# A fused attention, expert and mixing kernel: a short slot path for the first unit of tokens, one-hots on VectorE alone, fewer warming transpositions

## The chip, the cores and the metric

The kernel runs on one core of one Trainium2 chip. Its time is the device time of one execution in microseconds (us), and the median of several executions counts. The engines are TensorE (PE in the rows; PEld is its weight load), VectorE (DVE), ScalarE (ACT), GpSimd (POOL) and SyncE (SP, which here only issues transfers).

## What is computed

Two sequences of 768 tokens go through three stages. First a linear attention with decay, 8 heads of 64 dimensions, which gives x with 1536 rows of 512. Then a layer of 8 experts with one expert per token:

```python
fresh_e = int(np.argmax(logits[b, s]))
if s == 0 or local_gate[b, s] < 0.5:
    e = fresh_e
else:
    e = prev_e if prev_e >= 0 else fresh_e
h = np.maximum(x[b, s] @ w1[e], 0.0)
out[b, s] = p[e] * (h @ w2[e])
```

A token thus keeps the expert of the token in front of it unless its gate opens. Last comes a mixing layer over neighbouring tokens with three products and a sigmoid.

## The kernel before, in words

**Attention.** Tokens are worked through in NT = 12 tiles of 128. TensorE forms scores, states and x; each finished tile of x is copied to `keep` (L476), stored to x_dram (L480), and its logits are copied by `logits_copy` (L697).

**Routing.** Behind the last tile VectorE finds each token's expert by a chain of small dependent operations (L723 to L754); `link` makes each wait for the one in front. TensorE helps in between: it transposes the code (L1015), spreads the running maximum (L1017, L1018) and counts places (L1022 to L1025). Each token gets a `row` (0 to 127), a `col` (which column of the slot table) and a `value` (which token it is).

**Slot table.** The table `slots` has 128 rows and COLS = 96 columns; its columns 2j and 2j+1 hold the 256 token numbers of one unit of work. It is the product of two one-hots, summed over the 12 tiles: `slot_row` (128 columns per tile, by row) and `slot_col` (96 columns per tile, by col, times value). VectorE builds col_hit and slot_row for six tiles at a time (L757, L759), GpSimd multiplies col_hit by value into slot_col (L420), TensorE forms 12 products (L1031), and VectorE takes the table out of PSUM (L762). Behind this in VectorE's queue stand the plan of units (L764 to L777, `plan_done`) and the gate weights (L780 to L785, `num_done`).

**The first unit.** GpSimd fetches the tokens of columns 0 and 1 from x_dram by two indirect transfers into x_tok (`fetch`, L423 to L426). TensorE transposes them (`x_unit_transposes(0)`, L1049), ScalarE copies them to xh (L499), VectorE subtracts for xl (L790), and then the unit's products begin (L1038 to L1040). Each product is done as three, from high and low parts. Units follow one another, expert by expert; the weights of later experts are loaded by SP when wl is free (L322), and split by ScalarE (L508) and VectorE (L806) in their queues behind the unit's xh and xl.

**Warming.** `keep_warm(n)` (L928) issues n transpositions of the identity into a spare bank. They stand in TensorE's queue in front of the code (10, L1013), in front of the counts (8, L1020), in front of the slot products (12, L1026) and in front of the first unit's transpositions (30, L1079).

Each engine works through its queue in order, and order between engines is by semaphores: a wait holds back all that stands behind it on that engine. Nothing rearranges this at run time.

Of the kernel before, what the change touches and what calls it, by code (L numbers as in the profile page):

```python
# [25 lines left out]
ALU = mybir.AluOpType  # L26
# [3 lines left out]
F16 = mybir.dt.float16  # L30
BF16 = mybir.dt.bfloat16
I32 = mybir.dt.int32
U32 = mybir.dt.uint32
AX_X = mybir.AxisListType.X
P = 128


def mixer_kernel(nc, qk, kv, lam2, w_gl, w1, w2, mu, w_k, w_v, w_r, out):
    B, S, D = out.shape
# [4 lines left out]
    NC = S // P  # L44
    NT = B * NC
# [18 lines left out]
    with ctx:  # L64
        def sb(name, shape, dt=F32):
            return ctx.enter_context(nc.sbuf_tensor(name, shape, dt))
# [31 lines left out]
        def lay(at, end, *wanted):  # L98

            got = []  # L100
            for w in wanted:
                tensor, at = placed((at + 31) // 32 * 32, *w)
                got.append(tensor)
            assert at <= end, (at, end)
            return got
# [40 lines left out]
        cand, placed_in, shifted = lay(TEMP + 7168, REST, *[(n, [P, NT, E]) for n in ("cand", "placed_in", "shifted")])  # L146
        slot_row, col_hit, slot_col = lay(PART1, RAW, ("slot_row", [P, NT, P], F16), *[(n, [P, NT, COLS], F16) for n in ("col_hit", "slot_col")])
        slots, same, iota_tok, iota_unit, behind_unit, unit_e, unit_start = lay(
# [32 lines left out]
        value = sb("value", [P, NT])  # L181
        x_slots = sb("x_slots", [P, 2], U32)
        y_slots = sb("y_slots", [P, 2], U32)
        cnti = sb("cnti", [1, E], I32)
# [18 lines left out]
                 " iotas_done dve_step code_done code_ps run_done run_ps onehot_done upto_done place_ps exp_in exp_done"  # L203
                 " row_done value_done slot_row_done col_hit_done slot_col_done slots_ps slots_done x_slots_done y_slots_done num_done"
                 " plan_done raw_in raw_late half_done part_h part_l first_l"
# [153 lines left out]
        def _(pool):  # L359
# [53 lines left out]

            def per_token(x, b):
                return x[:, b * NC:(b + 1) * NC].unsqueeze(2).to_broadcast([P, NC, COLS])

            pool.wait_ge(s["value_done"], 1)
            for b in range(B):
                pool.wait_ge(s["col_hit_done"], b + 1)
                pool.tensor_tensor(slot_col[:, b * NC:(b + 1) * NC, :], col_hit[:, b * NC:(b + 1) * NC, :], per_token(value, b),  # L420
                                   ALU.mult).then_inc(s["slot_col_done"], 1)

            def fetch(rows):  # L423
                for a in range(2):
                    pool.indirect_dma_start(out=x_tok[a], out_offset=None, in_=x_dram[:, :],
                                            in_offset=bass.IndirectOffsetOnAxis(ap=rows[:, a:a + 1], axis=0)).then_inc(x_in[a], 16)  # L426

            pool.wait_ge(s["x_stored"], 16 * NT)
            for x in y_out:
                pool.wait_ge(x, 16)  # L430
            pool.wait_ge(s["slots_done"], 1)
            fetch(slots)
            pool.wait_ge(s["plan_done"], 1)
# [198 lines left out]
        def _(dve):  # L632
# [68 lines left out]
            for t in range(NT):  # L701
# [8 lines left out]
                if t > 0:  # L710
                    logits_copy(t - 1)
            logits_copy(NT - 1)
            dve.wait_ge(s["mu_in"], 16)
            dve.tensor_scalar(omu_sb[:, :, :], mu_sb[:, :, :], -1.0, 1.0, ALU.mult, ALU.add).then_inc(s["omu_done"], 1)


            dve.memset(tile_max[:, 0:1], 0.0)
            link(dve.memset(tcum[:, 0:1], 0.0))
            dve.wait_ge(s["logits_done"], FIRST + NT)
            dve.wait_ge(s["zeros_done"], 2)  # L720
# [34 lines left out]

            for b in range(B):
                dve.tensor_tensor(col_hit[:, b * NC:(b + 1) * NC, :], iota_row[:, 0:COLS].unsqueeze(1).to_broadcast([P, NC, COLS]),  # L757
                                  col[:, b * NC:(b + 1) * NC].unsqueeze(2).to_broadcast([P, NC, COLS]), ALU.is_equal).then_inc(s["col_hit_done"], 1)
                dve.tensor_tensor(slot_row[:, b * NC:(b + 1) * NC, :], iota_row[:, :].unsqueeze(1).to_broadcast([P, NC, P]),  # L759
                                  row[:, b * NC:(b + 1) * NC].unsqueeze(2).to_broadcast([P, NC, P]), ALU.is_equal).then_inc(s["slot_row_done"], 1)  # L760
            dve.wait_ge(s["slots_ps"], 1)
# [162 lines left out]
        def _(pe):  # L924
# [87 lines left out]
            pe.wait_ge(s["keep_done"], FIRST + NT)  # L1012
            keep_warm(10, psO)  # L1013
            pe.wait_ge(s["code_done"], 1)
# [10 lines left out]
            pe.matmul(psK[:, 0:E], lhsT=ones[:, :], rhs=upto[:, NT - 1:E * NT:NT], start=True, stop=True).then_inc(s["place_ps"], 1)  # L1025
            keep_warm(12, psO)  # L1026
            for n in range(NT):
                if n % NC == 0:
                    pe.wait_ge(s["slot_row_done"], n // NC + 1)
                    pe.wait_ge(s["slot_col_done"], n // NC + 1)  # L1030
                mm = pe.matmul(psS0[:, 0:COLS], lhsT=slot_row[:, n, :], rhs=slot_col[:, n, :], start=(n == 0), stop=(n == NT - 1))  # L1031
# [46 lines left out]

            keep_warm(30, psO)  # L1079
            x_unit_transposes(0)  # L1080
# [135 lines left out]
```

## Time and profile before

| | us |
|---|---|
| median of 3 runs | 474.72 |
| lowest and highest run | 472.32 and 477.49 |
| span of the profiled execution | 471.9 |
| TensorE busy in it | 443.7 (94%) |
| VectorE busy | 263.5 (56%) |
| ScalarE busy | 193.6 (41%) |
| GpSimd busy | 94.7 (20%) |

The profile is of one execution, and its span is a little below the lowest run. Times in rows count from the start of the span. The attention stage fills the first 76 us, routing and slots those from 76 to 97, the units those to 284, and the mixing layer the rest.

### The profile page before, as it was taken

What the parts mean: (1) busy time and instruction counts of PE and PEld (TensorE: products, weight loads), DVE (VectorE), ACT (ScalarE), POOL (GpSimd) and SP (SyncE); (2) the same over time, 40 slices, a digit from 0 to 9 for tenths busy, and PEclk for the clock granted to TensorE, in tenths of its full rate; (3) what the DMA queues carried; (4) which work ended last, traced back from release to release, by engine and by line L of the source; (5) the groups of instructions that cost most, each with busy time, mean ns of one, the idle gap of its engine ahead of it and who ended that gap; (6) DMA issues with size and microseconds to landing.
All of it is one profiled execution on the core that took longest, in us unless ns stands there. A gap on an engine that the chain in (4) does not pass through costs nothing.

```text
span 471.9 us, 8162 instructions
## 1 busy us (share of the span) xinstructions
PE 443.7 (94%) x2895; PEld 399.7 (85%) x2896; DVE 263.5 (56%) x421; ACT 193.6 (41%) x306; POOL 94.7 (20%) x102
## 2 busy tenths in 40 slices
PE   6799998579999999999999992899999999999997
PEld 6798897578989898989898981798899889889985
DVE  2776895673747474748383835885154454615401
ACT  1134332063636363635353532786245344624400
POOL 2535760421414141414141410000000000000000
PEclk9899999799999999999999997899999999999999
DMA  6999973153565756565658404400100010010001
GB/s 214 408 401 341 344 303 113 45 174 142 187 264 174 281 188 267 186 258 186 259 189 344 156 22 144 146 1 0 46 24 0 22 44 0 0 44 22 1 22 44
DMA packets 28476, 70.88 MB, mean 150 GB/s; under 512 B 3170, under 2 KB 4194, under 8 KB 28452
## 3 DMA queue, kind: packets, MB, share of 16 engines
q1 hardware_dynamic: 22946, 57.95, 33.8%
q0 software_dynamic: 2816, 9.18, 5.2%
q10 hardware_dynamic: 2690, 3.44, 2.0%
q8 instruction: 15, 0.25, 0.2%
q14 instruction: 9, 0.07, 0.1%
HBM read 59.79 MB, written 10.76 MB: 150 GB/s over the span
## 4 chain that ended last, share of the span: by engine, by line
PE 90%; DMA 4%; DVE 2%; issue 1%; POOL 1%; SPq 1%; ACT 0%; DVEq 0%; POOLq 0%; ACTq 0%
PE bank L1038 24%; PE bank L1040 24%; PE bank L1039 24%; PE bank L967 3%; PE bank L943 2%; PE bank L956 2%; PE bank L977 2%; PE bank L985 2%; PE bank L1049 2%; PE bank L931 2%; DMA keep<-y_dram 1%; PE bank L992 1%; DMA decay<-powers_dram 1%; POOL slot_col L420 1%; DMA powers_dram<-pw 1%
## 5 line engine op out<-in xcount | busy, mean ns | idle before, releaser
L1038 PE MATMUL bank<-xh,wh 128*128 128x256 f32 x256 | 72.6, 284 | 2.4 <-DVE xl L790 2.4
L806 DVE TENSOR_TENSOR wl<-raw,wh 128x1024 fp32r<-128x1024 f32 x64 | 73.4, 1219 | 1.6 <-ACT wh L508 1.6
L1040 PE MATMUL bank<-xh,wl 128*128 128x256 f32 x256 | 72.6, 283 | 0.0
L1039 PE MATMUL bank<-xl,wh 128*128 128x256 f32 x256 | 72.6, 283 | 0.0
L508 ACT ACTIVATE wh<-raw 128x1024 fp32r<-128x1024 f32 x64 | 61.7, 1052 | 1.5 <-issue 1.4
L1038 PEld LDWEIGHTS bank<-xh,wh 128*128 128x128 f32 x256 | 49.2, 192 | 3.0 <-DVE xl L790 2.7
L1038 PE MATMUL bank<-wh,hh 128*128 128x512 f32 x128 | 50.7, 396 | 0.0
L1039 PE MATMUL bank<-wl,hh 128*128 128x512 f32 x128 | 50.0, 391 | 0.0
L1040 PE MATMUL bank<-wh,hl 128*128 128x512 f32 x128 | 50.0, 390 | 0.0
L1039 PEld LDWEIGHTS bank<-xl,wh 128*128 128x128 f32 x256 | 49.2, 192 | 0.3
L1040 PEld LDWEIGHTS bank<-xh,wl 128*128 128x128 f32 x256 | 49.2, 192 | 0.0
L801 DVE COPY y_sb<-bank 128x512 f32<-128x512 f32 x16 | 11.1, 692 | 65.9 <-PE bank L1040 65.9
L1038 PE MATMUL bank<-xkh,wh 128*128 128x384 f32 x128 | 43.1, 337 | 1.1 <-DVE xkl L868 1.1
L1040 PE MATMUL bank<-xkh,wl 128*128 128x384 f32 x128 | 42.9, 335 | 0.0
L1039 PE MATMUL bank<-xkl,wh 128*128 128x384 f32 x128 | 42.9, 335 | 0.0
L451 POOL DMA_INDIRECT y_dram<-y_sb,y_slots x16 | 16.9, 1058 | 127.1 <-DVE y_sb L801 127.1
L504 ACT ACTIVATE hh<-bank 128x512 fp32r<-128x512 f32 x32 | 19.1, 597 | 53.2 <-PE bank L1040 52.4
L1038 PE MATMUL bank<-wh,kkh 128*128 128x512 f32 x96 | 37.4, 390 | 0.0
L1039 PE MATMUL bank<-wl,kkh 128*128 128x512 f32 x96 | 37.4, 390 | 0.0
L1040 PE MATMUL bank<-wh,kkl 128*128 128x512 f32 x96 | 37.4, 390 | 0.0
L876 DVE TENSOR_TENSOR kk<-kk 128x384 f32<-128x384 f32 x32 | 17.7, 558 | 31.2 <-ACT kk L584 31.2
L499 ACT ACTIVATE xh<-bank 128x512 fp32r<-128x512 f32 x18 | 9.8, 595 | 59.1 <-PE bank L1049 59.1
(161 smaller groups left out, 842.9 us busy)
## 6 DMA issues: line engine op xcount, KB each, us to landing
raw<-in_w_dram SPq DMA_DIRECT2D x64, 512.0 KB, 6.3
qk_sb<-in_qk_dram SPq DMA_DIRECT2D x12, 512.0 KB, 6.7
kv_sb<-in_kv_dram SPq DMA_DIRECT2D x12, 512.0 KB, 5.6
x_dram<-keep ACTq DMA_DIRECT2D x12, 256.0 KB, 5.8
keep<-y_dram SPq DMA_DIRECT2D x12, 256.0 KB, 5.8
out_dram<-o_sb SPq DMA_DIRECT2D x12, 256.0 KB, 2.0
raw<-in_w_k_dram SPq DMA_DIRECT2D x4, 512.0 KB, 10.0
raw<-in_w_v_dram SPq DMA_DIRECT2D x4, 512.0 KB, 7.5
```

The costliest lines, as they stand in the source:

```text
L451: pool.indirect_dma_start(out=y_dram[:, :], out_offset=bass.IndirectOffsetOnAxis(ap=y_slots[:, a:a + 1], axis=0), in_=y_sb[a], in_offset=N ...
L499: act.activation(xh[:, :, a * P:(a + 1) * P], by(psT[a][:, :], KD), ACT.Copy).then_inc(s["xh_done"], 1)
L504: act.activation(hh[:, 2 * f:2 * f + 2, :], by(psH[f][:, :], 2), ACT.Relu).then_inc(s["hh_done"], 1)
L508: act.activation(parts[1 - p][0][:, c, :], raw[:, c, :], ACT.Copy).then_inc(s["part_h"], 1)
L801: dve.tensor_copy(y_sb[a], psY[a][:, :]).then_inc(s["y_done"], 1)
L806: dve.tensor_tensor(parts[1 - p][1][:, c, :], raw[:, c, :], parts[1 - p][0][:, c, :].bitcast(F32), ALU.subtract).then_inc(s["part_l"], 1)
L876: dve.tensor_tensor(kk[f % KK], kk[f % KK], kk[f % KK], ALU.mult).then_inc(s["kk_done"], 1)
L931: pe.transpose(spare[:, 0:P], ident[:, :], ident[:, :])
L967: mm = pe.matmul(psO[DH * a:DH * (a + 1), pair * P:(pair + 1) * P], lhsT=kv_sb[t % RING][:, 1, h * DH:(h + 1) * DH], rhs=AT[t % 2][:, a, p ...
L1038: pe.matmul(ps, lhsT=a_high, rhs=b_high, start=start, stop=False)
L1039: pe.matmul(ps, lhsT=a_high, rhs=b_low, start=False, stop=False)
L1040: return pe.matmul(ps, lhsT=a_low, rhs=b_high, start=False, stop=stop)
```

## The change

Two columns of the slot table, those of the first unit, get a one-hot (`early_hit`), a product with value (`early_col`) and 12 matmuls of their own, and VectorE takes them into `early_slots`, from which GpSimd fetches the first unit's tokens; the full table follows. The matmuls of both wait for tiles in groups (three and four). `slot_row` and `slot_col` are built tile by tile by VectorE with tensor_scalar, the second with two operations at once, and GpSimd's products are gone. The first four tiles of slot_col stand in VectorE's queue in front of early_slots, the other eight behind it. The last logits_copy moves behind two memsets and the omu operation. Warming goes from 10 to 5 in front of the code, and from 30 to 14 in front of the first unit's transpositions. col_hit is dropped.

```diff
--- before.py
+++ after.py
@@ -144,7 +144,8 @@
         wr_parts = [x.rearrange("p (c o) n -> p c (o n)", o=2) for x in (wrh, wrl)]
 
         cand, placed_in, shifted = lay(TEMP + 7168, REST, *[(n, [P, NT, E]) for n in ("cand", "placed_in", "shifted")])
-        slot_row, col_hit, slot_col = lay(PART1, RAW, ("slot_row", [P, NT, P], F16), *[(n, [P, NT, COLS], F16) for n in ("col_hit", "slot_col")])
+        slot_row, slot_col, early_hit, early_col = lay(
+            PART1, RAW, ("slot_row", [P, NT, P], F16), ("slot_col", [P, NT, COLS], F16), *[(n, [P, NT, 2], F16) for n in ("early_hit", "early_col")])
         slots, same, iota_tok, iota_unit, behind_unit, unit_e, unit_start = lay(
             TEMP + 16384, REST, ("slots", [P, COLS], U32), ("same", [P, E * NT]), ("iota_tok", [P, NT, E]), ("iota_unit", [1, UNITS_MAX + 1]),
             ("behind_unit", [1, UNITS_MAX + 1, E]), ("unit_e", [1, UNITS_MAX + 1]), ("unit_start", [1, UNITS_MAX + 1]))
@@ -180,6 +181,7 @@
         colbase = sb("colbase", [P, NT])
         value = sb("value", [P, NT])
         x_slots = sb("x_slots", [P, 2], U32)
+        early_slots = sb("early_slots", [P, 2], U32)
         y_slots = sb("y_slots", [P, 2], U32)
         cnti = sb("cnti", [1, E], I32)
         cnt = sb("cnt", [1, E])
@@ -201,7 +203,7 @@
                  " mu_in omu_done qs_done scores_ps AT_done kdec_done update_ps"
                  " dstate_done state_done o_ps keep_done xT_done x_ps x_stored logits_ps logits_done"
                  " iotas_done dve_step code_done code_ps run_done run_ps onehot_done upto_done place_ps exp_in exp_done"
-                 " row_done value_done slot_row_done col_hit_done slot_col_done slots_ps slots_done x_slots_done y_slots_done num_done"
+                 " row_done value_done slot_row_done early_col_done slot_col_done early_slots_ps early_slots_done slots_ps slots_done x_slots_done y_slots_done num_done"
                  " plan_done raw_in raw_late half_done part_h part_l first_l"
                  " x_ps_done xh_done xl_done h_ps hh_done hl_done y_ps y_done"
                  " wr_in wrh_done wrl_done yw_dve yw_act yT_ps yT_dve yT_act edge_done prev_done mixed_done mixh_done mixl_done"
@@ -411,15 +413,6 @@
                 if t - 3 in range(CH):
                     first_low(t - 3)
 
-            def per_token(x, b):
-                return x[:, b * NC:(b + 1) * NC].unsqueeze(2).to_broadcast([P, NC, COLS])
-
-            pool.wait_ge(s["value_done"], 1)
-            for b in range(B):
-                pool.wait_ge(s["col_hit_done"], b + 1)
-                pool.tensor_tensor(slot_col[:, b * NC:(b + 1) * NC, :], col_hit[:, b * NC:(b + 1) * NC, :], per_token(value, b),
-                                   ALU.mult).then_inc(s["slot_col_done"], 1)
-
             def fetch(rows):
                 for a in range(2):
                     pool.indirect_dma_start(out=x_tok[a], out_offset=None, in_=x_dram[:, :],
@@ -428,8 +421,9 @@
             pool.wait_ge(s["x_stored"], 16 * NT)
             for x in y_out:
                 pool.wait_ge(x, 16)
+            pool.wait_ge(s["early_slots_done"], 1)
+            fetch(early_slots)
             pool.wait_ge(s["slots_done"], 1)
-            fetch(slots)
             pool.wait_ge(s["plan_done"], 1)
             total = all_units(pool)
             with pool.Fori(0, total) as u:
@@ -709,13 +703,11 @@
                     scale_q(t + 1)
                 if t > 0:
                     logits_copy(t - 1)
-            logits_copy(NT - 1)
             dve.wait_ge(s["mu_in"], 16)
             dve.tensor_scalar(omu_sb[:, :, :], mu_sb[:, :, :], -1.0, 1.0, ALU.mult, ALU.add).then_inc(s["omu_done"], 1)
-
-
             dve.memset(tile_max[:, 0:1], 0.0)
             link(dve.memset(tcum[:, 0:1], 0.0))
+            logits_copy(NT - 1)
             dve.wait_ge(s["logits_done"], FIRST + NT)
             dve.wait_ge(s["zeros_done"], 2)
             dve.wait_ge(s["iotas_done"], 13)
@@ -753,11 +745,24 @@
             dve.wait_ge(s["row_done"], 1)
             dve.tensor_tensor(value[:, :], back[:, :], row[:, :], ALU.subtract).then_inc(s["value_done"], 1)
 
-            for b in range(B):
-                dve.tensor_tensor(col_hit[:, b * NC:(b + 1) * NC, :], iota_row[:, 0:COLS].unsqueeze(1).to_broadcast([P, NC, COLS]),
-                                  col[:, b * NC:(b + 1) * NC].unsqueeze(2).to_broadcast([P, NC, COLS]), ALU.is_equal).then_inc(s["col_hit_done"], 1)
-                dve.tensor_tensor(slot_row[:, b * NC:(b + 1) * NC, :], iota_row[:, :].unsqueeze(1).to_broadcast([P, NC, P]),
-                                  row[:, b * NC:(b + 1) * NC].unsqueeze(2).to_broadcast([P, NC, P]), ALU.is_equal).then_inc(s["slot_row_done"], 1)
+
+            link(dve.tensor_tensor(early_hit[:, :, :], iota_row[:, 0:2].unsqueeze(1).to_broadcast([P, NT, 2]),
+                                   col[:, :].unsqueeze(2).to_broadcast([P, NT, 2]), ALU.is_equal))
+            dve.wait_ge(s["value_done"], 1)
+            dve.tensor_tensor(early_col[:, :, :], early_hit[:, :, :], value[:, :].unsqueeze(2).to_broadcast([P, NT, 2]),
+                              ALU.mult).then_inc(s["early_col_done"], 1)
+            for n in range(NT):
+                dve.tensor_scalar(slot_row[:, n, :], iota_row[:, :], row[:, n:n + 1], None, ALU.is_equal).then_inc(s["slot_row_done"], 1)
+
+            def columns(tiles):
+                for n in tiles:
+                    dve.tensor_scalar(slot_col[:, n, :], iota_row[:, 0:COLS], col[:, n:n + 1], value[:, n:n + 1],
+                                      ALU.is_equal, ALU.mult).then_inc(s["slot_col_done"], 1)
+
+            columns(range(0, 4))
+            dve.wait_ge(s["early_slots_ps"], 1)
+            dve.tensor_scalar(early_slots[:, :], psS1[:, 0:2], behind[:, 0:1], None, ALU.add).then_inc(s["early_slots_done"], 1)
+            columns(range(4, NT))
             dve.wait_ge(s["slots_ps"], 1)
             dve.tensor_scalar(slots[:, :], psS0[:, 0:COLS], behind[:, 0:1], None, ALU.add).then_inc(s["slots_done"], 1)
 
@@ -1010,7 +1015,7 @@
             x_transposes(NT - 1)
 
             pe.wait_ge(s["keep_done"], FIRST + NT)
-            keep_warm(10, psO)
+            keep_warm(5, psO)
             pe.wait_ge(s["code_done"], 1)
             pe.transpose(psX[0:NT, 0:P], code[:, :], ident[:, :]).then_inc(s["code_ps"], 1)
             pe.wait_ge(s["run_done"], 1)
@@ -1024,10 +1029,15 @@
             pe.matmul(psQ[:, 0:E * NT], lhsT=ones[:, :], rhs=upto[:, :], start=False, stop=True).then_inc(s["place_ps"], 1)
             pe.matmul(psK[:, 0:E], lhsT=ones[:, :], rhs=upto[:, NT - 1:E * NT:NT], start=True, stop=True).then_inc(s["place_ps"], 1)
             keep_warm(12, psO)
+            pe.wait_ge(s["early_col_done"], 1)
             for n in range(NT):
-                if n % NC == 0:
-                    pe.wait_ge(s["slot_row_done"], n // NC + 1)
-                    pe.wait_ge(s["slot_col_done"], n // NC + 1)
+                if n % 3 == 0:
+                    pe.wait_ge(s["slot_row_done"], n + 3)
+                mm = pe.matmul(psS1[:, 0:2], lhsT=slot_row[:, n, :], rhs=early_col[:, n, :], start=(n == 0), stop=(n == NT - 1))
+            mm.then_inc(s["early_slots_ps"], 1)
+            for n in range(NT):
+                if n % 4 == 0:
+                    pe.wait_ge(s["slot_col_done"], n + 4)
                 mm = pe.matmul(psS0[:, 0:COLS], lhsT=slot_row[:, n, :], rhs=slot_col[:, n, :], start=(n == 0), stop=(n == NT - 1))
             mm.then_inc(s["slots_ps"], 1)
 
@@ -1076,7 +1086,7 @@
                 x_unit_transposes(u + 1)
                 y_products(u, p, 1)
 
-            keep_warm(30, psO)
+            keep_warm(14, psO)
             x_unit_transposes(0)
             pe.wait_ge(s["plan_done"], 1)
             with pe.Fori(0, E // UNROLL) as ep:
```

## Rows read from the trace of the kernel before

**Rows 1.** The page, chain that ended last, shares by engine
```profile
PE 90%; DMA 4%; DVE 2%; issue 1%; POOL 1%; SPq 1%; ACT 0%; DVEq 0%; POOLq 0%; ACTq 0%
```

**Rows 2.** Chain in order of time, routing stage: start us, us, what
```profile
77.18 1.31 PE bank L931 x10
...
85.84 1.81 POOL slot_col L420
...
87.78 0.64 PE bank L1031 x6
88.42 5.87 PE bank L931 x30
...
97.61 0.38 PE bank L1038
```

**Rows 3.** Timeline of VectorE: start us, us, line, operation, tiles, [idle before <-releaser]
```profile
77.59 0.17 DVE L731 TENSOR_TENSOR code<-code,fresh 128x12 f32<-128x12 f32 x1
...
82.43 0.17 DVE L754 TENSOR_TENSOR value<-back,row 128x12 f32<-128x12 f32 x1
82.52 0.75 DVE L757 TENSOR_TENSOR col_hit<-iota_row,col 128x576 f16<-128x576 f16 x1
...
88.45 0.32 DVE L762 TENSOR_SCALAR slots<-bank,behind 128x96 uint32<-128x96 f32 x1 [1.83 <-PE bank L1031]
88.69 0.14 DVE L764 TENSOR_SCALAR cnti<-bank 1x8 int32<-1x8 f32 x1
...
92.60 0.17 DVE L785 TENSOR_TENSOR num<-num,den 128x12 f32<-128x12 f32 x1
95.55 1.29 DVE L790 TENSOR_TENSOR xl<-bank,xh 128x512 fp32r<-128x512 f32 x2 [2.77 <-ACT xh L499]
```

**Rows 4.** Timelines of TensorE and GpSimd in the same stage
```profile
78.33 0.27 PE L1015 MATMUL bank<-ident,code 128*12 128x128 f32 x1
85.29 0.41 PE L1031 MATMUL bank<-slot_col,slot_row 128*128 128x96 f16 x6 [2.77 <-POOL slot_col L420]
89.64 1.07 POOL L425 DMA_INDIRECT x_tok<-x_dram,slots  x1 [2.01 <-DVE slots L762]
91.02 0.97 POOL L425 DMA_INDIRECT x_tok<-x_dram,slots  x1 [0.30 <-issue]
94.12 1.05 PE L1049 MATMUL bank<-ident,x_tok 128*128 128x128 f32 x8
```

**Rows 5.** Tile x_tok: landings, first unit, then whole kernel; GpSimd's x_slots (ns min/median/max)
```profile
DMA to landing us min/median/max: 3.4/3.4/3.4
...
DMA to landing us min/median/max: 3.4/6.8/7.9
...
L439 POOL COPY x_slots<-slots x8: 185/1058/1069, 95.3 to 264.3; 128x2 uint32 x8
```

**Rows 6.** Stretches: us, TensorE busy (instructions), granted clock, DMA share, GB/s
```profile
14.20:18.40 4.20, 4.20 (x34) 0.60 1.02 408
82.50:86.70 4.20, 0.43 (x7) 1.00 0.00 0
86.70:93.50 6.80, 5.72 (x31) 0.50 0.24 62
95.10:97.60 2.50, 0.07 (x1) 1.00 0.01 3
288.00:298.30 10.30, 4.97 (x21) 0.51 0.84 273
```

**Rows 7.** Prices on VectorE: one group by line (mean ns), then a timeline
```profile
L746 DVE TENSOR_TENSOR placed_in<-bank,onehot 128x96 f32<-128x96 f32 x1 | 0.3, 259 | 0.3 <-PE bank L1025 0.3
...
294.46 0.49 DVE L851 TENSOR_SCALAR keep<-keep,num 128x512 f32<-128x512 f32 x1 [1.99 <-DMA keep<-y_dram]
294.87 0.69 DVE L855 COPY yT<-bank 128x512 f32<-128x512 f32 x1
```

## The prediction

> **What bounds the kernel now.** The chain that ended last is read first: 90% of the span is TensorE [rows 1], so an edit pays only where it lets TensorE start its dense work sooner, or costs where it leaves TensorE slower. Then the same chain in order of time around the routing stage [rows 2]. The reader is to see four links there: ten warming transpositions (L931) that end in front of the transposition of the routing code; the second GpSimd product for slot_col, 1.81 us; the last six slot products; and thirty warming transpositions, 5.87 us, behind which the first unit's tokens are transposed. The unit's first real product begins at 97.61. From there TensorE has work without a long pause until the y stage, and every loader, cast and store behind it waits for that work, so a shift of the 97.61 is worth its own size at the end.
>
> The thirty warming transpositions are the last releaser in that chain, but not the only one. The timeline [rows 4] and the landings [rows 5] show what ran beneath: GpSimd issues the two token fetches at 89.64 and 91.02, and each lands 3.4 us after its issue, at 93.04 and 94.42. The transpositions of x_tok run from 94.12 as eight in a row, the second four from about 94.6. Taking away warming alone would therefore gain only about 0.2 us: the second fetch is late next. The quantity to follow is the issue of the fetches.
>
> **Head of the stage.** Warming falls from ten to five in front of the code transposition (L1015). Ten ran from 77.18 to 78.33 [rows 2, 4], 0.115 each at the 2.4 GHz level; five end at 77.76. The code itself is finished at 77.59 + 0.17 = 77.76 [rows 3], and the moved logits_copy takes two memsets and a small operation (about 0.1 us) out from in front of it, so it isn't later. Gain 0.57 us, and all that follows up to `value` shifts by it: value's start goes from 82.43 to 81.86, the next VectorE start from 82.52 to 81.95.
>
> **Early columns.** early_hit and early_col are two dependent VectorE operations of 24 columns. The nearest row is value, 0.17 for 12 columns, with about 0.2 from one dependent start to the next; two of them put the first slot_row tile at 81.95 + 0.21 + 0.10 = 82.26. They cost 0.3 us that before did not have.
>
> **Tile operations.** slot_row becomes 12 tensor_scalar of 128 columns, slot_col 12 of 96 columns; the two col_hit and the two GpSimd products vanish. The trace has tensor_scalar with a per-partition scalar from a tile in two places. L762, 96 columns out of PSUM, took 0.32 where a tensor_tensor of the same size, L746, took 0.259: 0.06 us for the scalar. The next operation starts 0.24 after it [rows 3]; a column costs 1.03 ns (col_hit with 576 columns took 0.75, value with 12 took 0.17), so that is 0.10 of columns and 0.14 fixed. L851, 512 columns from SBUF to SBUF, lets the next start after 0.41 [rows 7]: less 0.14 that is 0.27, half of 512 x 1.03 ns. So this operation runs at two columns per 1.03 ns from SBUF. By that rate a slot_row tile costs 0.14 + 0.067 = 0.207 and a slot_col tile 0.19, with 0.03 more for half of a second scalar: 0.22. Bounds: fixed cost alone, 0.14 each; no fast rate, 0.27, and for slot_col with a whole second scalar 0.30. I take 0.207 and 0.22, as L851 is the same operation with the same operand places. The Trainium skill, page "VectorE: DVE Perf Modes", section "The perf-mode tier table", gives 16-bit tensor_scalar four columns per cycle; its half, two for 32-bit, agrees with L851, and no run here shows the four. By it a tile would cost about 0.17 and the forecast would be some 0.5 us lower (an estimate from that page).
>
> slot_row: 12 x 0.207 = 2.48, ends at 84.74. TensorE follows in groups of three; its last three end some 0.4 later (six at full clock took 0.41 [rows 4]), at 85.2, under the cover of columns(0..4), 4 x 0.22 = 0.88, which VectorE has queued in front of early_slots. They end at 85.62; without them early_slots would come 0.4 us sooner. early_slots, two columns out of PSUM, 0.2: done at 85.85, where slots were done at 88.45 + 0.32 = 88.77. The fetch's start thus moves by 2.9 us (0.57 of it from the head), with bounds 4.1 (0.14 each) and 1.8 (0.27 and 0.30).
>
> **Fetches.** GpSimd started 0.87 after slots [rows 3, 4] and 1.38 between the two; the x stores for which it also waits come from the attention stage before. What is new is that VectorE runs the other eight slot_col tiles, to 87.6, beside the issue. The rows bound what that can cost: the whole kernel's fetches land after 3.4 at the least and 6.8 in the median, and GpSimd's copy of x_slots takes 0.185 at the least and 1.058 in the median [rows 5], the long ones beside VectorE's streaming of weights. Here only 0.9 us of the eight tiles lie behind the first issue; I take 0.3, bounds 0 and 1.75 (GpSimd held to the end of the tiles). The Trainium skill, page "SBUF — State Buffer", section "SBUF: two separate sides", speaks against the change: GpSimd can't write descriptors while VectorE holds the shared port in a two-port mode, which tensor_scalar uses. The long copies in [rows 5] agree in kind; by the full rule the fetch would be held to 87.6.
>
> Sum: the second fetch lands at 85.85 + 0.87 + 0.3 + 1.38 + 3.4 = 91.8; its transpositions start then and not at 94.6: 2.8 us. The chain behind gets 0.2 shorter, as in the old one xl of the first half (95.55) stood in front of that of the second half, and now the halves come 1.4 apart. Gain 3.0 us.
>
> **What lies beside.** Slot products: slot_col ends at 87.6, TensorE at about 88.2. Fourteen warming transpositions: at 1.2 GHz 5.87/30 = 0.196 each, 2.7 us, to 90.9; at 2.4 GHz 1.6. Both end before the second landing, so they cost nothing; thirty would end at 94.1 and cost 2.3, so the cut is what the early fetch needs. VectorE: from slots_ps to num took 88.42 to 92.77, 4.35 us, all queued in front of xl; now it ends at 92.55, just when xl of the first half wants to start. That cover is gone if slot_col gets slower by 0.5 us. POOL's and ACT's next work (x_slots, weights) waits for xl or x_ps_done and moves along; SP's next load waits for wl and does too.
>
> **The clock.** [rows 6]: with 0.43 us of matmuls between 82.5 and 86.7 the granted clock went to 0.5 (1.2 GHz); it came back to 2.4 GHz at 93.5, after TensorE had been at work without a break from 87.78, 5.7 us. From 14.2 to 18.4 its mean is 0.6 and TensorE was busy all the time: some 3.4 us at 0.5, and it came back at the end, after 4.2 us of work. A pause of 2.5 us at 95.1 did not lower it. In the new order TensorE is sparse from 81.95 to 87.6 (24 small matmuls), so it falls as before; then it works from 87.6 to about 92.6, 4.8 us with a short gap, and pauses until about 94.6, less than the pause that lowered nothing. 4.8 us lies between the 4.2 and the 5.7 after which it rose, so whether the first unit starts at 2.4 GHz is nearly open. I take that it does, since the small matmuls in front add to the work.
>
> **Rivals.**
> B: the unit starts at 1.2 GHz for 3.4 to 6 us (stretches at that level lasted 3.4, 6.8 and 10.2 us in this trace). A microsecond of it loses 1 - 0.115/0.196 = 0.41, so 1.4 to 2.5, and 0.35 on the transpositions: gain 0.7, 474.0 us.
> C: GpSimd is held to the end of the tiles (the rule of the SBUF page): 1.45 more than taken, gain 1.5, 473.2 us. For it speak the 6.8 us landings; against it that those stood beside far longer VectorE work.
> D, slower: the same clock as in B, but low for as long as at 288 to 298.3 [rows 6], 10 us: 4.1 + 0.35 - 3.0 = +1.5, 476.2 us. It decides from 2.65/0.41 = 6.5 us at 1.2 GHz behind the first product. Against it: TensorE was busy for only half of those 10.3 us, while the first unit's products follow one another without a gap.
> E: the tiles cost their fixed 0.14 and GpSimd is not held: gain 4.1 + 0.2 + 0.2 = 4.5, 470.2 us.
> F: the tiles run at 0.27 and 0.30: slots come at 89.8, num at 94.2, and VectorE's queue is the bound: first product at 96.3, gain 1.3, 473.4 us.
>
> **How the numbers follow.** The sum is made against the profiled execution, span 471.9, which becomes 468.9. The three runs' median, 474.7, is 2.8 above that span (the runs go from 472.3 to 477.5); I take the difference over to the median: 474.7 - 3.0 = 471.7. Chances: this case 0.42, B 0.22, C 0.10, D 0.12, E 0.08, F 0.06. The range reaches from a little below E to a little short of D with the runs' own spread: 469.3 to 475.9. One per cent is 4.7 us, about what a measurement of this kernel can tell from no change. Only E, with some spread of the runs, gets beyond it: faster 0.13; slower only from the worst of D: 0.07; within 1% 0.80.
>
> **What would show it.** slot_row tiles 0.2 us apart; early_slots done near 85.9 and the first x_tok fetch near 87; second landing near 91.8; the first product of the first unit near 94.6 with a granted clock of 1.0. A clock of 0.5 there is B or D by its length; fetches starting over 1.5 us behind early_slots are C; VectorE busy with num when xh is finished is F. The forecast is wrong if the stage behind 97.61 doesn't shift as a whole.

## The result

The changed kernel takes 472.26 us against 476.38 before (medians of 17 runs each); the ratio is 0.9923, with a 95% interval of 0.9896 to 0.995. That is 3.7 us or 0.8% faster, between 2.4 and 5.0; the medians themselves lie 4.1 apart. The forecast was 3.0 us faster, 471.7 from a median of three runs of 474.7, and within one per cent.

The profiled executions differ by less: spans of 470.3 after and 471.9 before. To see why, the span is cut at three marks that both kernels have: the last copy to keep, the first product of the first unit, and the last copy to y_sb. The marks stand in the timelines of before and after:

```profile
76.53 0.60 ACT L476 ACTIVATE keep<-bank 128x512 f32<-128x512 f32 x1 [0.79 <-PE bank L992]
...
97.61 0.38 PE L1038 MATMUL bank<-xh,wh 128*128 128x256 f32 x1 [2.45 <-DVE xl L790]
...
284.54 0.69 DVE L801 COPY y_sb<-bank 128x512 f32<-128x512 f32 x1 [3.99 <-PE bank L1040]
```

```profile
77.79 0.60 ACT L470 ACTIVATE keep<-bank 128x512 f32<-128x512 f32 x1 [0.79 <-PE bank L997]
...
95.31 0.57 PE L1048 MATMUL bank<-xh,wh 128*128 128x256 f32 x1 [2.45 <-DVE xl L795]
...
283.48 0.69 DVE L806 COPY y_sb<-bank 128x512 f32<-128x512 f32 x1 [3.99 <-PE bank L1050]
```

| stage, us | before | after | difference |
|---|---|---|---|
| to the last copy to keep | 76.53 | 77.79 | +1.26 |
| from there to the first product | 21.08 | 17.52 | -3.56 |
| from the first product to the last y copy | 186.93 | 188.17 | +1.24 |
| from there to the end | 187.36 | 186.82 | -0.54 |

The change touches nothing in front of the last copies; the 1.26 is this execution's (in the second profile of the changed kernel, below, the copy starts at 76.68). The -0.54 of the last row is in large part of that kind too: in the second pair of profiles it is -0.2. What the change does stands in the two middle rows: 3.56 us won in front of the first product, 1.24 given back behind it.

The timeline of the stage after (start us, us; it stands beside [rows 3, 4]) shows the win:

```profile
83.13 0.17 DVE L746 TENSOR_TENSOR value<-back,row 128x12 f32<-128x12 f32 x1
...
83.53 2.04 DVE L755 TENSOR_SCALAR slot_row<-iota_row,row 128x128 f16<-128x128 f16 x12
...
85.47 0.95 DVE L759 TENSOR_SCALAR slot_col<-iota_row,col,value 128x96 f16<-128x96 f16 x4
...
86.33 0.22 DVE L764 TENSOR_SCALAR early_slots<-bank,behind 128x2 uint32<-128x2 f32 x1
86.46 2.03 DVE L759 TENSOR_SCALAR slot_col<-iota_row,col,value 128x96 f16<-128x96 f16 x8
...
87.42 1.07 POOL L418 DMA_INDIRECT x_tok<-x_dram,early_slots  x1 [16.01 <-DVE early_slots L764]
...
88.80 0.97 POOL L418 DMA_INDIRECT x_tok<-x_dram,early_slots  x1 [0.30 <-issue]
...
91.60 1.27 PE L1059 MATMUL bank<-ident,x_tok 128*128 128x128 f32 x8
...
93.33 0.17 DVE L790 TENSOR_TENSOR num<-num,den 128x12 f32<-128x12 f32 x1
93.41 1.28 DVE L795 TENSOR_TENSOR xl<-bank,xh 128x512 fp32r<-128x512 f32 x2
```

Counted from the last copy to keep, value starts at 5.34 in place of 5.90, and the second fetch is issued at 11.01 in place of 14.49. The fetches land as before:

```profile
DMA to landing us min/median/max: 3.3/3.3/3.4
```

The stretches after (us, TensorE busy, granted clock; they stand beside [rows 6]) show what is given back. The granted clock is a share of full speed, 1.0 being 2.4 GHz and 0.5 being 1.2 GHz:

```profile
87.90:91.30 3.40, 2.76 (x16) 0.50 0.49 125
91.30:92.90 1.60, 1.55 (x12) 0.99 0.15 61
92.90:94.70 1.80, 0.00 (x0) 1.00 0.01 5
94.70:98.20 3.50, 2.89 (x13) 0.51 0.19 40
```

The clock is back at 2.4 GHz from 91.3, TensorE finishes its transpositions, pauses from 92.9 to 95.3, and in the pause the clock falls again. The first 2.9 us of products run at 1.2 GHz, where a product of 256 columns starts 0.21 behind the last and not 0.12.

### The profile page after: what moved, and what is told of

Same layout as the page of the kernel before. It is cut to its first block, busy times and chain, and to the rows that moved or that the text cites. A ratio compares the mean times of both kernels' runs of the same rounds, so it can differ in the third digit from the quotient of the medians.

```text
span 470.3 us, 8165 instructions
## 1 busy us (share of the span) xinstructions
PE 443.5 (94%) x2886; PEld 398.2 (85%) x2887; DVE 264.0 (56%) x444; ACT 193.5 (41%) x306; POOL 90.4 (19%) x100
## 4 chain that ended last, share of the span: by engine, by line
PE 89%; DVE 4%; DMA 4%; issue 1%; SPq 0%; ACT 0%; POOL 0%; DVEq 0%; POOLq 0%; ACTq 0%
PE bank L1048 25%; PE bank L1050 25%; PE bank L1049 24%; PE bank L972 3%; PE bank L961 3%; PE bank L948 2%; PE bank L982 2%; PE bank L990 2%; PE bank L1059 1%; PE bank L997 1%; DMA keep<-y_dram 1%; DMA decay<-powers_dram 1%; DMA powers_dram<-pw 1%; DMA y_dram<-y_sb,y_slots 1%; DVE slot_col L759 1%
```

## The experiments

Ratios are to the kernel before, timed on the same chip beside each kernel. The medians come from several sessions, in which the kernel before stood between 474.5 and 476.4, so kernels are compared by their ratios. "Fetch" is the start of the second fetch, "product" the start of the first product, both counted from the last copy to keep; "unit" is the third row of the table. Theory: the earlier fetch carries the win, the clock in the first unit takes part of it. Rivals: shorter warming, or one-hots on VectorE, carry it.

| kernel | median us | ratio and interval | fetch | product | unit |
|---|---|---|---|---|---|
| before | 476.38 | 1 | 14.49 | 21.08 | 186.93 |
| changed | 472.26 | 0.9923 (0.9896 to 0.995) | 11.01 | 17.52 | 188.17 |
| no short path | 474.55 | 0.9987 (0.996 to 1.0014) | 13.32 | 19.99 | 188.65 |
| short path, old one-hots | 474.29 | 0.9998 (0.9966 to 1.003) | 10.77 | 20.82 | 188.32 |
| head alone | 473.62 | 0.9979 (0.9951 to 1.0008) | 15.33 | 21.80 | 186.91 |
| changed, warming 30 | 471.47 | 0.9921 (0.9886 to 0.9955) | 11.03 | 18.43 | 186.93 |
| changed, 18 behind | 472.03 | 0.9929 (0.9898 to 0.996) | 12.40 | 20.28 | 186.93 |
| before, 18 behind | 474.64 | 0.9988 (0.9958 to 1.0018) | 14.48 | 21.63 | 186.91 |
| changed, num later | 471.14 | 0.9885 (0.9821 to 0.9948) | 12.41 | 19.03 | 186.90 |
| four edits (e_best) | 469.75 | 0.9876 (0.9827 to 0.9924) | 10.69 | 17.23 | 186.92 |
| the same without the 12 (e_best2) | 472.27 | 0.9945 (0.992 to 0.9971) | 10.68 | 17.30 | 188.34 |
| changed, second profile | 471.63 | 0.9931 (0.9904 to 0.9959) | 11.03 | 17.54 | 188.33 |
| before, second profile | 474.21 | 1.0001 (0.9967 to 1.0035) | 14.49 | 21.07 | 186.90 |

**No short path.** The table's first two columns again serve the first unit. Shown is GpSimd's part; the one-hot, the matmuls and the copy of the short path are left out too:

```diff
-            pool.wait_ge(s["early_slots_done"], 1)
-            fetch(early_slots)
             pool.wait_ge(s["slots_done"], 1)
+            fetch(slots)
```

> The changed kernel without the short slot path: early_hit, early_col, their 12 matmuls and early_slots are left out, the first unit's tokens are fetched from the full table; tile-by-tile one-hots and warming 5 and 14 stay. Stages are measured from the start of the last copy to keep (76.53 before, 77.79 after) to the first product: 21.1 us before, 17.5 after. Theory (the short path carries most of it): slots are done about 0.4 us sooner than in the changed kernel, but the fetches start 2.4 us later; first product 19.6 us behind the keep copy, time about 1.5 us under the kernel before (ratio 0.997). Rival (the one-hots on VectorE and the shorter warming carry it, the short path adds nothing): 17.5 us, ratio 0.992 as for the changed kernel.

Timelines of VectorE, GpSimd and TensorE, and a stretch of the first unit (as above):

```profile
88.15 0.32 DVE L760 TENSOR_SCALAR slots<-bank,behind 128x96 uint32<-128x96 f32 x1 [0.59 <-PE bank L1029]
90.71 0.97 POOL L418 DMA_INDIRECT x_tok<-x_dram,slots  x1 [0.30 <-issue]
...
97.38 0.57 PE L1036 MATMUL bank<-xh,wh 128*128 128x256 f32 x1 [2.13 <-DVE xl L788]
97.40:101.30 3.90, 3.90 (x18) 0.50 0.61 151
```

The product comes 19.99 behind the last keep copy, close to the 19.6 expected and 2.5 behind the changed kernel. The one-hots on VectorE and the head bring 1.1 us to the product, the short path 2.5. The first 3.9 us of products run at 1.2 GHz, the unit loses 1.7 by it, and nothing is left in the time.

**Short path with the old one-hots.** VectorE's wide tensor_tensor and GpSimd's products stay; the products stand behind the fetches. GpSimd's part of the edit, against the changed kernel:

```diff
             pool.wait_ge(s["early_slots_done"], 1)
             fetch(early_slots)
+            pool.wait_ge(s["value_done"], 1)
+            for b in range(B):
+                pool.wait_ge(s["col_hit_done"], b + 1)
+                pool.tensor_tensor(slot_col[:, b * NC:(b + 1) * NC, :], col_hit[:, b * NC:(b + 1) * NC, :], per_token(value, b),
+                                   ALU.mult).then_inc(s["slot_col_done"], 1)
```

> The kernel before with the head of the change, warming 14 and the short slot path, but the one-hots as before: slot_row by two wide tensor_tensor of VectorE, col_hit behind early_slots, and slot_col by GpSimd, whose two products stand behind its fetches. Theory (the short path pays only when GpSimd is rid of the products): early_slots come 2.9 us behind value in place of 3.4, so the fetch starts sooner than in the changed kernel, 9.1 us behind the last keep copy in place of 9.6; but the full table waits for GpSimd's fetches and then 3.6 us of products, the plan of units comes some 10.5 us behind early_slots, and the first product follows it: about 20.4 us behind the last keep copy in place of 17.5; ratio 0.997 to 1.000. Rival (the short path alone carries the gain, and moving the products to VectorE adds nothing): 17.0 to 17.5 us, ratio 0.992.

As the theory had it. Timelines of GpSimd, VectorE and TensorE of this kernel:

```profile
85.69 1.41 POOL L420 DMA_INDIRECT x_tok<-x_dram,early_slots  x1 [15.44 <-DVE early_slots L767]
...
88.39 2.26 POOL L431 TENSOR_TENSOR slot_col<-col_hit,value 128x576 f16<-128x576 f16 x2
...
91.47 0.32 DVE L772 TENSOR_SCALAR slots<-bank,behind 128x96 uint32<-128x96 f32 x1 [5.32 <-PE bank L1047]
94.16 0.15 DVE L787 TENSOR_SCALAR unit_col<-unit_e 1x15 int32<-1x15 f32 x1
95.71 1.28 DVE L800 TENSOR_TENSOR xl<-bank,xh 128x512 fp32r<-128x512 f32 x2
...
97.45 0.58 PE L1054 MATMUL bank<-xh,wh 128*128 128x256 f32 x1 [2.39 <-DVE xl L800]
```

The tokens are asked for sooner than in the changed kernel, but the table waits for GpSimd, the plan (unit_col) ends at 94.31, and the product begins 3.1 us behind it. The unit also loses 1.4 (188.32): TensorE pauses from 95.1, and the clock is at 0.5 when the product begins. So the parts belong together: the short path pays only if the full table does not get much later, since the plan comes from behind it. Here GpSimd's products make the table late.

**The head alone.**

> The kernel before with the head of the change alone: five warming transpositions in place of ten in front of the code, and logits_copy moved. Theory: the code's transposition starts 0.57 us sooner and all behind it moves along: first product 20.5 us behind the last keep copy in place of 21.1; ratio 0.9988. Rival (the warming kept the clock up): the granted clock falls in front of 82 us, and the stretch gets longer than 21.1; ratio over 1.0.

The time, 0.9979, can't be told from the 0.9988 expected, nor from no change. Its profile met an execution in which the clock was at 0.5 from 77.3 to 84.1; it fell in the 0.7 us in which TensorE waits for the last keep copy, 0.3 us before the warming began:

```profile
77.30:84.10 6.80, 6.00 (x29) 0.50 0.17 63
```

The routing stage then takes longer (fetch 15.33). The same happened in three profiles of kernels made from the changed one ("18 behind", "num later" and the one with long operations below): their first fetch is issued at 11.0 and not at 9.6. As the clock fell in front of the warming, five in place of ten can't be what let it fall in this execution; but it fell in four of the nine profiles with five and in none of the three with ten, and what decides it, the runs don't show. The head's 0.56 us is read from value in the changed kernel.

**Warming 30 again.**

```diff
-            keep_warm(14, psO)
+            keep_warm(30, psO)
             x_unit_transposes(0)
```

> The changed kernel with 30 warming transpositions in front of the first unit's transpositions again, as before the change. Theory (the early fetch needs the shorter warming): the transpositions wait for the end of the warming, 1.8 us later at 2.4 GHz and 3.1 at 1.2 GHz than with 14; from the last keep copy to the first product 19 to 20 us in place of 17.5, but the first unit at 2.4 GHz, 186.9 in place of 188.2. Together 0.5 to 1.5 us over the changed kernel, ratio to the kernel before 0.995 to 0.997. Rival (the cut of the warming is what made the kernel faster): 21 us to the first product, ratio 1.000.

Product 0.9 later, unit 1.24 shorter, ratio the same. The thirty took 4.75 us and ended at 92.45, as the clock came back within them; the pause in front of the product is then 1.7 us, and the clock stays up. So the cut of the warming, which I had thought necessary, brings nothing that these runs can tell: what it gives to the transpositions it takes from the clock. Timelines of VectorE and TensorE:

```profile
93.71 1.29 DVE L795 TENSOR_TENSOR xl<-bank,xh 128x512 fp32r<-128x512 f32 x2 [1.35 <-ACT xh L493]
95.06 0.39 PE L1048 MATMUL bank<-xh,wh 128*128 128x256 f32 x1 [1.73 <-DVE xl L795]
```

Here the product begins 0.06 us behind the end of xl (95.00).

**Warming in the pause.** 18 transpositions behind those of the first unit, in the changed kernel and in the one before:

```diff
             x_unit_transposes(0)
+            keep_warm(18, psO)
```

> The changed kernel with 18 more warming transpositions behind the first unit's transpositions, in the pause of 2.4 us in front of the first product. Theory (what the changed kernel gives back is the clock of the first unit): granted clock 1.0 at the first products; from the first product to the last y copy 186.9 us as in the kernel before in place of 188.2; time 0.6 to 1.2 us under the changed kernel, ratio to the kernel before about 0.990. Rival (the 1.2 us come from other waits of the unit stage, a late weight split or fetch): 188.2 stays and the ratio stays at 0.992.

> The kernel before with the same 18 transpositions behind the first unit's transpositions. Theory (in the kernel before the clock is up at the first products in every execution): no change, ratio 0.999 to 1.001, and the runs spread over 6 us as before. Rival (the long runs of the kernel before, 476 to 479, are executions in which the clock falls in the pause in front of the first product): the long runs vanish, ratio 0.994 to 0.997, spread below 4 us.

The unit is back at 186.93 in the changed kernel, but in its profile the eighteen ran partly at 1.2 GHz, took 2.4 us behind transpositions that were late themselves, and held the first product by more than a microsecond. The time, 0.9929, doesn't show the gain expected. In the kernel before the time does not move either, and its unit was not short of clock in any profile. The rival, that its long runs come from there, stays open: the ratio speaks against it, but the twelve runs spread over 3.9 us, with no mean granted clock under 0.97, where nine of the 31 runs of the kernel before beside them had one under 0.97 and took 476.6 to 478.8.

**Gate weights later.** The six operations to num go behind the first two xl.

> The changed kernel with the six operations of the gate weights (den, num) moved in VectorE's queue from in front of the first unit's two xl to behind them. Theory (in the changed kernel VectorE's queue, slots to plan to num to xl, is the last link in front of the first product): xl starts as soon as xh is there, first product 17.0 us behind the last keep copy in place of 17.5. Rival (the landing of the second fetch is still the last link): 17.5 stays. By time alone half a microsecond can't be told; the profile decides.

This profile has its routing stage at 1.2 GHz, so its 19.03 doesn't compare with 17.5; and by its four runs the kernel can't be told from the changed one. The product comes 6.62 us behind its own second fetch; in the changed kernel, with num in front, 6.51. In e_best, which has the same edit at 2.4 GHz, xl ends at 92.71 and the product begins at 93.87 only, where with warming 30 it took 0.06 from the one to the other. So the end of xl is not the last link, though the chain of waits of the changed kernel runs through it:

```profile
93.04 0.26 DVE num L789
...
94.31 0.39 DVE xl L795
94.70 0.61 issue
95.31 0.57 PE bank L1048
```

The line to look at is "issue": 0.61 us in which the profile sees no reason.

**Long VectorE operations beside the fetch.** They stand directly behind early_slots (the tile and the semaphore are not shown):

```diff
+            for i in range(12):
+                dve.tensor_scalar(spare_f16[:, i, :], flat(slot_row[:, 0:8, :]), 1.0, None, ALU.mult).then_inc(s["spare_step"], 1)
+            dve.wait_ge(s["spare_step"], 12)
             columns(range(4, NT))
```

> The changed kernel with 12 more tensor_scalar on VectorE, 1024 columns of fp16 each from SBUF to SBUF, directly behind early_slots: some 4 us of VectorE work, dependent on nothing, beside GpSimd's two fetch issues. They are left without use. Rival C (GpSimd is held while VectorE runs such operations; the rule of the Trainium skill, page SBUF — State Buffer): the first fetch starts or lands up to 4 us later, landing 5 to 7 us behind its issue in place of 3.3, or the issue itself takes over 2 us in place of 1.07. Theory (not held, as with the eight tiles): issue 0.87 us behind early_slots, 1.0 us long, landing 3.3 us. The slot table comes some 4 us later in either case, so the first product does too, for the plan.

Timelines of VectorE and GpSimd in this kernel:

```profile
86.66 4.11 DVE L766 TENSOR_SCALAR spare_f<-slot_row 128x1024 f16<-128x1024 f16 x12
90.81 1.86 DVE L759 TENSOR_SCALAR slot_col<-iota_row,col,value 128x96 f16<-128x96 f16 x8
...
87.63 4.09 POOL L418 DMA_INDIRECT x_tok<-x_dram,early_slots  x1 [17.40 <-DVE early_slots L764]
...
92.02 0.97 POOL L418 DMA_INDIRECT x_tok<-x_dram,early_slots  x1 [0.30 <-issue]
```

GpSimd's issue takes 4.09 in place of 1.07, ending 0.95 us behind the last long operation, and the first fetch lands 6.4 us behind its start (one execution, 474.81 us). Rival C's mechanism exists, and it agrees in this execution with the rule of the Trainium skill's page "SBUF — State Buffer", section "SBUF: two separate sides", that GpSimd can't write descriptors while VectorE runs a two-port operation.

With the change's eight short tiles GpSimd is not held: the issue beside them took 1.07 (changed kernel), and the second one, 0.97, ran here beside such tiles as well. It is VectorE that waits a little. Tile slot_col in the changed kernel, then without the short path, where no issue runs beside it (ns min/median/max):

```profile
L759 DVE TENSOR_SCALAR slot_col<-iota_row,col,value x12: 296/306/496, 85.5 to 88.0; 128x96 f16<-128x96 f16 x12
L754 DVE TENSOR_SCALAR slot_col<-iota_row,col,value x12: 299/301/303, 84.9 to 87.3; 128x96 f16<-128x96 f16 x12
```

The one of 0.496 us runs beside the first issue and ends within 0.02 us of its end (88.49 and 88.50); so it is in all seven profiles that have such tiles beside that issue and no long operations. In the changed kernel it is the last tile, so the slot products, and the plan behind them, come 0.2 us later.

**Four edits together, and without the twelve.** Gate weights later, two slot_col tiles in front of early_slots, warming between the groups of slot matmuls and ahead of the wait for the last keep copy, and 12 transpositions in the pause. Of the diff this is the part at the first unit:

```diff
-            keep_warm(14, psO)
+            keep_warm(10, psO)
             x_unit_transposes(0)
+            keep_warm(12, psO)
```

> The changed kernel with the four things that its profile points to: gate weights behind the first xl; two tiles of slot_col in front of early_slots in place of four; warming set into the pauses between the slot matmuls (18 in front, 2 between the groups of three, 5 between the groups of four, 10 behind) and 12 behind the first unit's transpositions; and the warming in front of the code moved ahead of the wait for the last keep copy (8, in place of 5 behind it). Theory: the granted clock stays at 1.0 from 80 us to the first product, early_slots 0.4 us sooner, first product 16.4 us behind the last keep copy in place of 17.5, first unit 186.9 in place of 188.2: 2 us under the changed kernel, ratio to the kernel before 0.987. Rival (warming in between delays the slot matmuls as much as the clock gives): first product at 17.5 or later, ratio 0.992.

> The kernel e_best without the 12 transpositions behind the first unit's transpositions; all else as there. Theory (those 12 only keep the clock; the first product starts a fixed 3.2 us behind the second landing, as it did in the kernel before, the changed kernel and e_best): first product again 17.2 us behind the last keep copy, and the granted clock stays or falls by how the pause lies; ratio 0.987 to 0.990. Rival (the 12 delayed the first product): first product at 16.5 us.

e_best is the fastest of all, 469.75. The two differ in the twelve alone, and their stretches (e_best, then e_best2) show what these do:

```profile
82.00:93.80 11.80, 8.73 (x82) 1.00 0.16 48
93.80:97.00 3.20, 3.13 (x26) 1.00 0.22 59
```

```profile
91.30:93.60 2.30, 0.00 (x0) 1.00 0.05 14
93.60:97.00 3.40, 3.20 (x15) 0.51 0.25 65
```

The second line of e_best2 has the clock at 0.51: without the twelve it falls just as the product begins, and the unit takes 188.34 in place of 186.92. With them it is 1.00 from 82 us on. The product itself begins at the same time (17.23 and 17.30), so they delay nothing. The first product of e_best came 0.3 us sooner than in the changed kernel and not the 1.1 expected, as the fetch moved by just 0.3.

**Second profiles of both kernels.**

> The changed kernel once more, for a second profile. Theory (what the clock takes from the first unit differs from one execution to the next): the first fetch 9.6 or, where the clock falls in the routing stage, 11.0 us behind the last keep copy; first product 3.2 us behind the second landing; first unit 186.9 where the clock is up at its first product and 188 to 189 where it isn't. Rival (the clock is low at the first product in every execution of the changed kernel): 188.2 again.

> The kernel before once more, for a second profile. Theory: first fetch 13.1 us behind the last keep copy, or 14.4 where the clock falls in the routing stage; first product 3.2 us behind the second landing; first unit 186.9. Rival (the kernel before loses the clock in its first unit too, in part of its executions, which would be why its runs spread over 7 us): 188 to 189.

Both repeat the two middle stages of the first ones within 0.2 us: 17.54 and 188.33, 21.07 and 186.90. So the loss in the first unit is no accident of one execution of the changed kernel. With num later, where the clock fell in the routing stage, it was up at the product (unit 186.90), and the product was 1.5 later instead.

## Why the prediction was right, and where it was not

**Head.** 0.57 us forecast; value starts 0.56 sooner. Right.

**Tiles.** Forecast 0.207 per slot_row tile and 0.22 per slot_col tile. The chain of waits after has twelve slot_row in 1.95 us, 0.163 each: the slot_row step was mis-sized by 0.53 us in all. If the fixed part is 0.14 here too, which was read from an operation out of PSUM, the 128 columns took about 0.02, so L851's two columns per 1.03 ns is too slow for them. The four per cycle of the Trainium skill's page "VectorE: DVE Perf Modes", section "The perf-mode tier table", fits better; the estimate made from it, some 0.5 us less, was the closer one. The slot_col tiles start 0.214 apart, as forecast, though they have fewer columns than slot_row: the second scalar, the second operation or a slower rate costs 0.05 more, and these rows do not separate them. early_slots were done 3.42 behind value, not 3.99.

**Fetches.** 0.87 to the issue and 1.38 between the two, as read before. The 0.3 us for GpSimd being held was not needed; landing 3.3. Rival C's price was too high as well: an issue due at 86.72 and held to 87.6 loses 0.9 us and not the 1.75 counted from early_slots.

**To the first product.** Forecast 3.0, measured 3.56. The two sizes above add 0.53 and 0.3; against them stands what I gave to the way behind the landing, 0.2 for transpositions that start with it and 0.2 for the halves of xl, of which 0.1 came. That way is not bound by transpositions, xh and xl. From the second landing (issue plus 3.4) the product comes 3.2 us later in the kernel before (94.42 to 97.61), 3.1 after (92.2 to 95.31) and again 3.1 in e_best (90.73 to 93.87), though xl, num and warming end at other places in between; with the old one-hots it comes 3.1 behind the plan. TensorE's own way from there into the loop over units (the wait for the plan, reads of registers, loop entry) fits this; no run took a piece of it away, so this is argued and which piece costs most is open. In the changed kernel the plan ends at 92.01, just in front of the second landing at 92.2. An estimate from these rows: a still earlier fetch alone would gain no more than about 0.2 us, since the plan would then be the last to come.

**Warming.** That fourteen would end before the second landing was right (91.76 against 92.2). That thirty would cost 2.3 us was wrong: 0.9, since the clock rises within them.

**The clock.** This step failed. That the clock would be back before TensorE's pause was right (from 91.3). But I took it that the first unit starts at 2.4 GHz, because a pause of 2.5 us had not lowered the clock in the kernel before [rows 6]. In both profiles of the changed kernel a pause of 2.4 us did, as did one of 2.4 with the old one-hots and one of 2.6 in e_best2; in both profiles of the kernel before and in that of the head alone one of 2.4 did not. So the length of a pause alone does not tell, and what was read as a property of pauses was one of that place; what decides it stays open. By the prediction's own signs the case that came is rival B: a clock of 0.5 at the first product, and a stage behind it that does not shift as a whole. B's price was 1.4 to 2.5 for the products; it cost 1.24 and 1.43. B's gain of 0.7 was passed because the fetch moved further than forecast.

**The sum.** 3.56 - 1.24 = 2.3 us by the two middle stages, against 3.0 forecast: two errors of opposite sign, so that the forecast came as near as it did by luck in part. The timed runs give 3.7 (2.4 to 5.0) and, repeated, 0.9931, 3.3 (1.9 to 4.6). The 2.3, and 2.1 in the second pair of profiles, lie at the lower end of this or just under it. The mean granted clock of the runs shows part of the reason. Of 92 runs of the kernel before with a clock on record, 26 have one under 0.97 and a median of 477.3, the others 473.9; of 27 runs of the changed kernel 9 have one under 0.97 and a median of 472.9, the others 471.2. Among the runs at 0.97 and more, as the four profiles are, the difference is 2.7; among the rest it is 4.4. In which stage these lose their clock, no profile shows.

## What to carry to other kernels

Find which transfer lands last in front of the dense work and move its issue; here 2.5 of the 3.56 us in front of the first product came from asking for two columns of a table before the other 94, and it paid only since the rest of the table stayed quick. Look at the granted clock right behind every pause that a change makes or moves: twelve transpositions in a pause were worth 1.4 us by the profiles (3.3 by the ratios, whose intervals just overlap). A chain of waits names what ended last, not what would end last next: taking num out of it did not bring the product nearer to the landing.

## What the runs showed of the hardware

GpSimd's issue of an indirect transfer was held for 3 us by a row of 1024-column fp16 tensor_scalar on VectorE (one execution), and not by 96-column ones that started 0.214 us apart; of these, one took 0.496 us in place of 0.305 and ended with the issue. A tensor_scalar with a per-partition scalar cost 0.163 us from start to start for 128 fp16 columns, and one with two scalars and two operations 0.214 for 96. Of six profiles of kernels that are the same up to the first fetch, three met the clock at 1.2 GHz in the routing stage, at a cost of 1.4 us to the fetch. A pause of 2.4 to 2.6 us in front of the first product lowered TensorE's clock in four profiles and left it up in three.
